# An attention and two-layer feed-forward kernel reworked to go by pairs of heads, with the queries' low parts of the first tile subtracted on VectorE

## What was changed

- Jobs are ordered by pair of heads. The output bank, the sums, the normalisation, the sinks' transpose and weighting, and the buffer of values belong to a pair (128 columns of x) and not to a head or a whole segment.
- The transpose of x is done for each pair as soon as it is normalised. ScalarE writes the high part of x straight from PSUM and VectorE the low part; the copy of x in SBUF is gone, and the two parts cover all three tiles. The first network's result leaves PSUM in the same way.
- The raw query is loaded once and not into both halves of the partitions, the key with one transfer and not two. The first job is loaded and cut in two pieces.
- Low parts of the queries: jobs 0 to 7 (the first tile) on VectorE, all later ones on GpSimd. Before, all were on VectorE.
- All copies of transposed probabilities are ScalarE's; before, every second one of the first tile was VectorE's. The first five weight casts are VectorE's.
- Fillers: 8 and then 3 ahead of the attention; before, 16 ahead of it and one after every unit of the first tile.
- After the first tile's attention, the first two chunks' matmuls over three quarters of x come before those over the last quarter. Each step has its own lag in the order. The masks and the test of the limits take fewer instructions; the late ring has 18 weight slots and not 19.

```diff
-EARLY, LATE, STAGES, GDEPTH, PTN, OUTS = 13, 19, 3, 3, 3, 4
-FILLERS, FILL_BANK = 16, 5
+EARLY, LATE, STAGES, GDEPTH, PTN, OUTS, VALUES = 13, 18, 3, 3, 3, 4, 3
+EARLY_QUERIES = 8
+FILLERS, LATER_FILLERS, FILL_BANK = 8, 3, 5
+ALONE = dict(scores=0, neg=.5, exp=1, high_q=.1, high_k=.1, low_q=.6, low_k=.6, load=1, gather=1.9, turn_sinks=3.2, copy_sinks=3.5, weigh_sinks=4.3, turn=2.1, copy=2.5,
+             weigh=4, norm=4.6, turn_x=6.3, high_x=6.6, low_x=7.1, values=4.1, sinks=1.5)
...
+FIRST_STAGES, FIRST_CUTS = (8, 10, 12), (17, 21, 25, 29, 33)
...
-        self.jobs = [(s, hb) for s in range(len(self.segments)) for hb in range(self.hpb)]
+        self.per = P // hd
+        self.jobs = [(s, kc * self.per + n) for t in range(self.nt) for kc in range(self.kc)
+                     for s in range(len(self.segments)) if self.segments[s][0] == t for n in range(self.per)]
...
-        who = "vector" if self.geo.job(j)[2] == 0 and n % 2 == 0 else "scalar"
...
+            if last and j == geo.jobs_of(t, kc)[-1]:
+                place(at, "norm", pair)
+                place(at, "turn_x", action=lambda kc=kc: self.turn_x(t, kc))
+                place(at, "high_x", t, kc)
+                place(at, "low_x", t, kc)
...
-        self.layout = {"S": [0, 4], "T": [2, 6], "O": [3, 7]}
+        self.layout = {"S": [0, 4, 1], "T": [2, 6], "O": [3, 7], "X": [5]}
...
-            if what == 4:
-                self.add("fill")
...
-        self.cut_x(0, 0)
...
+            if (net, t) == (0, 0) and f < 2:
+                if f == 0:
+                    self.up(net, t, 0, "in", 0, geo.kc - 1)
+                    self.up(net, t, 1, "in", 0, geo.kc - 1)
+                self.up(net, t, f, "in", geo.kc - 1)
...
-        xT = sbuf(ctx, "xT", [P, KC, geo.tokens])
-        xh = sbuf(ctx, "x_high", [P, KC, TILE], F32R)
-        xl = sbuf(ctx, "x_low", [P, KC, TILE], F32R)
+        xh = sbuf(ctx, "x_high", [P, KC, geo.tokens], F32R)
+        xl = sbuf(ctx, "x_low", [P, KC, geo.tokens], F32R)
...
-                vec.tensor_tensor(qcut[HD:P, i, 0:nq], qraw[HD:P, i, 0:nq], qcut[HD:P, i, 0:nq].bitcast(F32),
+                vec.tensor_tensor(qcut[HD:P, i, q1:q2], qraw[:, i, q1:q2], qcut[0:HD, i, q1:q2].bitcast(F32),
                                   ALU.subtract).then_inc(sem["s_low_q"], 1)
...
-                elif kind == "low":
+                elif kind == "low_q" and at[0] < EARLY_QUERIES:
                     low_q(*at)
...
+                elif kind == "low_x":
                     t, kc = at
+                    own.wait_ge("s_x_high0", t * KC + kc + 1)
+                    vec.tensor_tensor(x_low(t, kc), bank[order.bank[("turn_x", t, kc)]][:, :],
+                                      x_high(t, kc).bitcast(F32), ALU.subtract).then_inc(sem["s_x_low0"], 1)
...
+                elif kind == "high_x":
                     t, kc = at
                     own.wait_ge("s_turned_x", t * KC + kc + 1)
+                    sca.copy(x_high(t, kc), bank[order.bank[("turn_x", t, kc)]][:, :]).then_inc(sem["s_x_high0"], 1)
...
+            def low_q(j, n=0):
+                if j < EARLY_QUERIES:
+                    return
+                own.wait_ge("s_low_q", geo.cut_before(j, n))
...
+                gps.tensor_tensor(qcut[HD:P, i, q1:q2], qraw[:, i, q1:q2], qcut[0:HD, i, q1:q2].bitcast(F32),
+                                  ALU.subtract).then_inc(sem["s_low_q"], 1)
```

More of the change, by code:

```diff
@@ L48, in __init__ @@
         self.maxq = max(len(s[2]) for s in self.segments)
+        self.maxv = max(sum(n for *_, n in self.values_of(t)) for t in range(self.nt))
         self.maxk = max(s[2][-1] - max(s[2][0] - 1, 0) + 1 for s in self.segments)
@@ L55, in job, with values_of, jobs_of, last_job @@
         return s, hb, t, b, qbs, max(qbs[0] - 1, 0)
+    def values_of(self, t):
+        found, place = [], 0
+        for s, (tt, b, qbs) in enumerate(self.segments):
+            if tt == t:
+                k0 = max(qbs[0] - 1, 0)
+                found.append((s, b, k0, place, qbs[-1] - k0 + 1))
+                place += qbs[-1] - k0 + 1
+        return found
+    def jobs_of(self, t, kc):
+        return [j for j, (s, hb) in enumerate(self.jobs) if self.segments[s][0] == t and hb // self.per == kc]
+    def last_job(self, s):
+        return max(j for j, (x, _) in enumerate(self.jobs) if x == s)
     def last_unit(self, j):
@@ L65, in with_sinks, with pair_of, place_of, sinks_in @@
         return sum(bool(self.outside(self.job(i)[4])) for i in range(j + 1))
+    def pair_of(self, j):
+        s, hb = self.jobs[j]
+        return self.segments[s][0] * self.kc + hb // self.per
+    def place_of(self, j, n):
+        s, hb, t, b, qbs, k0 = self.job(j)
+        return b * self.nb + qbs[n] - t * self.tb
+    def sinks_in(self, b):
+        return max(len(self.outside(s[2])) for s in self.segments if s[1] == b)
+    def sinks_of(self, pair):
+        jobs = [j for j in self.jobs_of(*divmod(pair, self.kc)) if self.outside(self.job(j)[4])]
+        return jobs, [self.place_of(jobs[0], n) for n in self.outside(self.job(jobs[0])[4])]
+    def cuts_of(self, j):
+        nq, nk = self.keys_of(j)
+        if j > 0:
+            return [(0, nq, 0, nk)]
+        return [(0, 2 * P, 0, 2 * KB), (2 * P, nq, 2 * KB, nk)]
+    def cut_before(self, j, n=0):
+        return j + 1 if j > 0 else n
+    def cut_until(self, j, n):
+        return j + 2 if j > 0 else 1 + n // 2
     def keys_of(self, j):
@@ L78, in __init__ @@
         self.bank, self.opened, self.emptied, self.turn = {}, {}, {}, {}
-        self.made = {}
-        self.copier = {}
+        self.made, self.reader, self.sinks_seen = {}, {}, set()
+        self.cut_by = {}
         self.steps_up, self.steps_down = 0, 0
@@ L155, in cut_weights @@
         self.owner[slot] = (side, net, self.geo.nt - 1 if (kind, f) in self.resident else t, f)
-        if n + STAGES < len(self.loads):
-            self.add("stage", n + STAGES)
+        if n >= 1 and n - 1 + STAGES < len(self.loads):
+            self.add("stage", n - 1 + STAGES)
     def cut_of(self, net, t, f, kind):
@@ L199, in attention, with place @@
         due = []
[L201 to L204, removed]
+        def place(at, stage, *what, action=None):
+            due.append((at + lag[stage], len(due), action if action else lambda: self.add(stage, *what)))
         for m, u in enumerate(units):
             j, n = geo.units[u]
-            at = m * pace
-            due.append((at, 0, lambda u=u: self.scores(u)))
-            if n == 0 and j + 1 < len(geo.jobs):
[L211 to L219, removed]
@@ L220, in attention @@
-        end = (len(units) - 1) * pace + weigh_lag
-        for kc in range(geo.kc):
-            due.append((end + x_lag * (kc + 1), 5, lambda kc=kc: self.turn_x(t, kc)))
+            at, kc, b = m * pace, geo.jobs[j][1] // geo.per, geo.job(j)[3]
+            pair = t * geo.kc + kc
+            outside, last = geo.outside(geo.job(j)[4]), u == geo.last_unit(j)
+            place(at, "scores", action=lambda u=u: self.scores(u))
+            place(at, "neg", u)
+            place(at, "exp", u)
+            if n == 0 and j + 1 < len(geo.jobs):
+                begin = at + (2 * pace if j == 0 else 0)
+                for stage in ("high_q", "high_k", "low_q", "low_k"):
+                    place(begin, stage, j + 1)
+                if j + 3 < len(geo.jobs):
+                    place(begin, "load", j + 3)
@@ new lines, in attention @@
+            if n == 0 and j == geo.jobs_of(t, kc)[0] and pair <= geo.nt * geo.kc - VALUES:
+                place(at, "values", pair + VALUES - 1)
+            if outside and b not in self.sinks_seen:
+                self.sinks_seen.add(b)
+                place(at, "sinks", b)
+            if last and outside:
+                place(at, "gather", j)
+            place(at, "turn", action=lambda u=u: self.turn_prob(u))
+            place(at, "copy", u)
+            place(at, "weigh", action=lambda u=u: self.weigh(u))
@@ new lines, in attention @@
+            if last and j == geo.sinks_of(pair)[0][-1]:
+                place(at, "turn_sinks", action=lambda pair=pair: self.turn_sinks(pair))
+                place(at, "copy_sinks", pair)
+                place(at, "weigh_sinks", pair)
+            if last and j == geo.jobs_of(t, kc)[-1]:
[3 more added lines that the diff above has]
+                place(at, "low_x", t, kc)
@@ L238, in tick, with up @@
             self.beside.pop(0)[2]()
-    def up(self, net, t, f, kind):
-        self.take_bank("up", ("up", net, t, f, kind))
+    def up(self, net, t, f, kind, first=0, end=None):
+        end = self.geo.kc if end is None else end
+        if first == 0:
+            ring = self.layout["up"]
+            reader = self.reader.get(ring[(self.turn.get("up", -1) + 1) % len(ring)])
+            if reader:
+                self.have(*reader)
+            self.take_bank("up", ("up", net, t, f, kind))
         cut = self.cut_of(net, t, f, kind)
-        self.steps_up += 1
```

(179 more changed lines are left out.)

487 lines of the change are left out of this document (202 added, 285 removed).

## The program it belongs to

```python
# 2 batches, 8 heads, 768 positions, 64 per head; 4 sinks, window 128
scores = scale * q @ k.T                                   # per head
keep   = (key < n_sink) | ((rel >= 0) & (rel < window))
a      = softmax(where(keep, scores, -1e9))                # sum + 1e-9
x      = (a @ v), heads side by side                       # 1536 x 512
h      = x @ w_in                                          # 512 -> 2048
g      = where(h >= 1, h, where(h <= -1, 0, (h + 1)**2 / 4))
x      = g @ w_out                                         # 2048 -> 512
out    = (sigmoid(x @ w_gate) * (x @ w_val)) @ moe2_w_out  # 512 -> 1536 -> 512
```

## Baseline

| what | value |
|---|---|
| time, median of 3 runs | 714.25 us (714.22 to 715.68) |
| the profiled execution, its own time | 715.2 us |
| its span in the profile | 712.6 us |
| PE busy | 690.7 us (97%) x3330 |
| PEld busy | 560.2 us (79%) |
| DVE busy | 326.1 us (46%) |
| ACT busy | 299.2 us (42%) |
| POOL busy | 232.0 us (33%) |
| chain that ended last | PE 81%, DVE 8%, ACT 3%, DMA 3% |

### One profiled run, no edit

The page is one execution under the profiler, slowest core; times in us unless marked ns, Lnnn a source line. Parts: engine busy times, 40 slices in busy tenths (PEclk is TensorE's granted clock), DMA queues, the critical chain, the costliest instruction groups (busy, mean ns, idle before and its releaser), DMA issues.

```text
span 712.6 us, 9127 instructions
## 1 busy us (share of the span) xinstructions
PE 690.7 (97%) x3330; PEld 560.2 (79%) x3336; DVE 326.1 (46%) x672; ACT 299.2 (42%) x679; POOL 232.0 (33%) x179
## 2 busy tenths in 40 slices
PE   7898999999899999999999999999999999999998
PEld 4676887888778877888887878888888888888886
DVE  7795766676665566446554732111221122211121
ACT  3685555655554555446455551112421122411122
POOL 4473124554521354327488660002400010400011
PEclk7999999999999999999999999999999999999999
DMA  8653223535231231214355341000220001400001
GB/s 219 190 147 102 70 66 91 174 111 161 75 98 50 78 108 46 74 45 132 90 163 161 106 144 32 1 0 30 79 99 1 0 16 30 148 16 0 1 16 59
DMA packets 63132, 57.52 MB, mean 81 GB/s; under 512 B 4688, under 2 KB 47696, under 8 KB 63088
## 3 DMA queue, kind: packets, MB, share of 16 engines
q1 hardware_dynamic: 62928, 56.68, 27.2%
q10 hardware_dynamic: 160, 0.26, 0.1%
HBM read 53.77 MB, written 3.15 MB: 80 GB/s over the span
## 4 chain that ended last, share of the span: by engine, by line
PE 81%; DVE 8%; ACT 3%; DMA 3%; POOL 2%; issue 2%; DVEq 0%; ACTq 0%; POOLq 0%
PE bank L474 23%; PE bank L476 22%; PE bank L475 22%; PE bank L536 4%; PE bank L514 2%; PE bank L499 2%; POOL weight_low_early L885 2%; PE bank L541 1%; DVE half_activated L723 1%; PE bank L500 1%; DMA weight_stage<-in_w_val 1%; DVE q_cut L620 1%; DVE x_low L715 1%; ACT weight_high_early L810 1%; DMA weight_stage<-in_w_in 1%
## 5 line engine op out<-in xcount | busy, mean ns | idle before, releaser
L885 POOL TENSOR_TENSOR weight_low_early<-weight_stage,weight_high_early 128x512 fp32r<-128x512 f32 x119 | 161.9, 1365 | 389.5 <-ACT weight_high_early L810 389.0
L730 DVE TENSOR_TENSOR g_full<-bank,half_activated 128x512 f32<-128x512 f32 x84 | 58.0, 691 | 189.1 <-PE bank L476 161.8
L474 PE MATMUL bank<-x_high,weight_high_early 128*128 128x512 f32 x312 | 127.1, 408 | 2.9 <-issue 2.4
L476 PE MATMUL bank<-x_high,weight_low_early 128*128 128x512 f32 x312 | 122.6, 393 | 0.0
L475 PE MATMUL bank<-x_low,weight_high_early 128*128 128x512 f32 x312 | 122.5, 393 | 0.0
L845 ACT CAST g_high<-g_full 128x512 fp32r<-128x512 f32 x84 | 51.9, 618 | 111.1 <-DVE g_full L730 110.6
L735 DVE TENSOR_TENSOR g_low<-g_full,g_high 128x512 fp32r<-128x512 f32 x84 | 72.3, 860 | 48.7 <-ACT g_high L845 47.9
L810 ACT CAST weight_high_early<-weight_stage 128x512 fp32r<-128x512 f32 x119 | 72.4, 615 | 35.1 <-PE bank L476 10.9
L779 ACT ACTIVATE prob<-neg_scores,neg_max 128x260 f32<-128x260 f32 (+1 forms) x96 | 47.4, 493 | 80.9 <-DVE neg_max L661 80.4
L474 PE MATMUL bank<-g_high,weight_high_early 128*128 128x512 f32 x192 | 79.6, 415 | 0.0
L476 PE MATMUL bank<-g_high,weight_low_early 128*128 128x512 f32 x192 | 75.3, 392 | 0.0
(11 more groups left out here) (92 smaller groups left out, 1062.6 us busy)
## 6 DMA issues: line engine op xcount, KB each, us to landing
weight_stage<-in_w_mid SPq DMA_DIRECT2D x42, 256.0 KB, 2.7
weight_stage<-in_w_in SPq DMA_DIRECT2D x40, 256.0 KB, 2.7
weight_stage<-in_w_out SPq DMA_DIRECT2D x20, 256.0 KB, 2.6
weight_stage<-in_w_gate SPq DMA_DIRECT2D x18, 256.0 KB, 2.8
weight_stage<-in_w_val SPq DMA_DIRECT2D x18, 256.0 KB, 2.9
q_raw<-in_qT SPq DMA_DIRECT2D x30, 128.0 KB, 3.0
out<-out_stage SPq DMA_DIRECT2D x12, 256.0 KB, 2.1
k_raw<-in_kT SPq DMA_DIRECT2D x16, 165.0 KB, 3.0
```

What stands on the lines that cost most here:

```text
L474: ten.matmul(dst, lhs[0], rhs[0], start=first, stop=False)
L476: return ten.matmul(dst, lhs[1], rhs[0], start=False, stop=last)
L730: vec.tensor_tensor(gfull[:, i, :], bk[:, :], half[:, i, :], ALU.max if net == 0 else ALU.mult).then_inc(sem["s_full"], 1)
L885: gps.tensor_tensor(slot_low[slot], wstage[:, n % STAGES, :], slot_high[slot].bitcast(F32), ALU.subtract).then_inc(sem["s_weight_low"], 1)
```

## Forecast, written ahead of the run

TensorE, busy nearly throughout from 64.2 us with its feed-forward matmuls untouched, was taken as the bound. Savings of 9.4 (pace), 3.5 (end), 2 (start) and 3.5 us (seams) summed to 18.4 us, so 696 us, between 688 and 704.

## Timing with the edit

Run time went up by 5.4%.

The changed kernel takes 752.45 us (752.11 to 753.75), the kernel before beside it 714.24 us: a ratio of 1.0538, with a 95% interval of 1.0514 to 1.0561. It is slower by 38 us, where 18 us less were forecast.

A forecast was written before the change was run, and what follows sets the result against it.

The forecast's parts named there:

- three things: All the change could shorten: the first tile's attention, the seams between tiles, and a few small matmuls; no separate size.
- three engines share the limit: First tile's attention: VectorE busy 9.07 of 10 us, ScalarE 8.94, TensorE 9.77 with its fillers.
- 1.25 us a unit: First tile's attention, 32 units: estimated time each after the change, against 1.54 us before; saves 9.4 us.
- The sum behind it: All savings together, from the first tile's attention, its start and end, and the seams: 18.4 us, giving 696 us.
- a faster pace (9.4 us): First tile's attention: less time per unit as TensorE loses fillers and VectorE copies; 9.4 us saved.
- a shorter end (3.5): Last normalisation's end to first feed-forward matmul: 4.4 us falls to about 1 us; 3.5 us saved.
- start (2): Start of the first tile's attention: shorter mask and limit steps, first job in two pieces; may give 2 us.
- The seams between tiles: Between tiles x is no longer copied and cut in one go; 3.5 us gained over all seams.
- Keeping the queries' low parts on VectorE gives back none of that: First tile's attention: VectorE making the queries' low parts costs nothing of the relief from moved fillers and copies; size zero.
- The rival that was named: First tile's attention: TensorE without fillers gets half the clock, 0.8 us more per unit, 25 us lost, 721 us; slower 0.04.

## Review

### Why the prediction was wrong

**The main cause: the keys' load became one transfer whose leading dimension repeats the source twice, and such a transfer ran at 50 GB/s.** The forecast weighed compute engines, fillers and order, and started from "the change can only shorten" three things. It put the new form of the key load at nothing without a reason, though the list of changes names it. In the changed kernel the chain shows keys taking 11.7 us from issue to landing, where each of two transfers took 3.6 us (median), and queries and weights queued behind them (a query load took 10.2 us and not 3.0). With only this load put back into two transfers the changed kernel takes 714.42 us and not 752.45. The load alone, put into the kernel before, takes it from 713.81 to 747.23 us. Two broadcast transfers of half the columns each, as many and as large as before, stay slow (757.41 us, one run). So the form of this load is the cause of the loss; that its size of two and not the repetition makes it slow is not shown by a run of its own.

**The step that failed first: three engines share the limit of the first tile's attention, so taking work from VectorE and TensorE gives 1.25 us a unit.** In the first half of that attention the loads set the pace instead: keys were cut for jobs of four units at 17.1, 24.0, 30.5 and 37.5 us, 6.8 us apart or 1.7 us a unit, while VectorE was busy only 5.69 of 10 us from 40 to 50 us. Before, no load was on this part of the chain, and the keys landed in 3.6 us; the argument took for granted that they would stay off it.

**The sum behind it was wrong too: without the slow load 18.4 us were still not gained.** With keys in two transfers the time is 714.42 us, a ratio of 1.0022 (0.9999 to 1.0046). With the first two feed-forward chunks in the usual order as well (the plain start) it is 711.08 us, 0.9976 (0.9956 to 0.9996). The profile of the latter splits the sum:

- The first tile's attention: a faster pace (9.4 us), a shorter end (3.5) and start (2) were to bring 14.9 us. The first feed-forward matmul came at 52.4 us and not at 64.2, so 11.8 us. Start (2.0) and end (3.7) came out as forecast. The pace was the term that was mis-sized: from the first minimum at 7.92 to the last normalisation at 51.23 us it is 1.35 us a unit, which gives 6.1 us.
- The seams between tiles were to give 3.5 us more. From the first feed-forward matmul to the end of the span it was 655.7 us (708.1 less 52.4) and before 648.4: a loss of 7.3 us. TensorE idled 11.7 us between 100 and 350 us, before 5.1. x is transposed per pair now, and TensorE waits for a pair's normalisation at five of these places, 5.3 us in all, where before it waited once for 0.5 us. Its waits for the scores' minimum grew too, from 1.3 to 4.6 us. That the five stops are the loss is not shown: with the transposes moved later they fell to 2.0 us, but the next pair's weighting then waited 10.9 us for the same bank, and the kernel took 726.36 us.
- The split start, three quarters of x for two chunks first, was counted as a gain in the end term. Without it the kernel is some 3 us faster (711.08 against 714.42 us, in different sets of runs).

**"Keeping the queries' low parts on VectorE gives back none of that" was wrong by about 4 us.** With keys in two transfers and GpSimd subtracting from the third job on the time is 710.56 us, a ratio of 0.9953 (0.9919 to 0.9987), against 714.42 us. The pace of the first tile is then 1.27 us a unit, close to the 1.25 that was forecast, and 1.35 us where VectorE subtracts. VectorE is not full there (7.25 of 10 us from 40 to 50 us), but its subtractions are 5.9 us of the chain up to 52 us, and 1.1 us of it where GpSimd has them.

**The rival that was named, half the clock through the attention for want of fillers, happened in part and is not the cause.** Its price of 0.8 us a unit came from no row. In the changed kernel the granted clock was 0.50, that is 1.2 GHz, from 50 to 70 us, and from 54.6 to 72 us TensorE at that clock set the pace. As an estimate from the weighting matmuls (0.75 us there, 0.39 us at the full clock) the low clock cost at most some 8 of these 17.4 us. The clock had stayed at 1.00 through the stretch with the least work (3.23 of 10 us, from 10 to 20 us). It fell at about 49 us, after TensorE had been busy 0.78 of 2 us from 44 to 46 us. With the slow load alone in the kernel before, which has all its fillers, it was 0.50 from 20 to 30 us, and 0.99 there without that load. With keys in two transfers and the plain start, without fillers between units, it was 1.00 from 20 to 100 us. By these runs the low clock came with the waits for loads. A share for the fillers is not excluded: with the transposes moved later, keys in two transfers, it was 0.83 from 20 to 30 us and from 50 to 60 us.

### What to carry to other kernels

Read a diff's loads as carefully as its compute: a load that lands in 3.6 us and is not on the chain can become the pace of a stage when its form changes, even if bytes stay the same and transfers are fewer. Look at what stands outermost in a transfer; here a repetition of two in front cost 38 us, and two plain transfers in its place gave them back. When an engine looks like the limit, look also at which of its instructions stand on the chain: a subtraction moved off a VectorE that was not full gained about 4 us. And work moved from one place per tile to one per pair can bring a wait with it each time; here it shared a bank with the next step, and the one later place that was tried cost more.

### What the runs showed of the hardware

A transfer with a leading dimension of two that repeats its source ran at a DMA share of 0.13 and 50 GB/s, as two of 16 engines would, and in two transfers of half the size the slices stayed at 37 to 49 GB/s between other loads. Loads of other buffers, of plain form and issued behind such transfers on the same queue, were held up with them: 128 KB of queries landed in 10.2 us, and in 3.0 us once the keys came in two plain transfers.

TensorE's four weighting matmuls took 0.75 us at a granted clock of 0.50 and 0.39 us at 1.00.
